# A new order of the first batch's spectral work on ScalarE and VectorE, with its 24 pairs loaded into places of their own

### Which function is being tuned?

```python
X = np.fft.rfft(x, axis=1)                       # x: 4 x 3008 x 256
Yr = Xr @ w_r - Xi @ w_i + b_r
Yi = Xr @ w_i + Xi @ w_r + b_i
Y = sign(Y) * maximum(abs(Y) - 0.01, 0)          # real and imaginary part alone
y = np.fft.irfft(Y, n=3008, axis=1)
h = y.reshape(12032, 256) @ w_in                 # 256 x 2048
out = (maximum(h, 0) + alpha * minimum(h, 0)) @ w_out
```

### Which lines change?

Pairs 0 to 23 get a place each, in memory that the later weight chunks take afterwards, and a semaphore each, and their loads wait for no product. Table 1 is issued behind pairs 0 to 3, table 2 behind pairs 4 to 6. ScalarE and VectorE run one plain loop over the pairs, without the separate last two rounds. In it the next spectrum (of pair p + 2) stands behind find_above(p) on ScalarE and behind shrink(p) on VectorE; copy_inv(p - 2) and the split of an inverse table stand behind split_shrunk(p), and the table's split comes one pair later. TensorE's order is as before.

```diff
+        with nc.sbuf_tensor("first_pairs", [P, 2, 4 * DIM * CHUNKS // 2], F32) as held:
+            first_pairs = held
         wout_hi, wout_lo = (sb(f"wout_{h}", [P, CHUNKS, 2, DIM], F32R) for h in ("hi", "lo"))
...
+        def pair_place(p):
+            if p < PAIRS:
+                at = 2 * DIM + p % (PAIRS // 2) * DIM
+                return first_pairs[:, p // (PAIRS // 2), at:at + DIM]
+            return pair_raw[:, p % 4, :]
+
+        def pair_arrived(eng, p):
+            if p < PAIRS:
+                eng.wait_ge(first_loaded[p], 16)
+            else:
+                eng.wait_ge(pair_loaded[p % 4], 16 * ((p - PAIRS) // 4 + 1))
...
                 if p >= PAIRS + 4:
                     sp.wait_ge(pair_lo_done, p - PAIRS - 3)
-                elif p >= 4:
-                    sp.wait_ge(spec_mm, p - 3)
...
-                sp.dma_start(pair_raw[:, p % 4, :], fwd_pairs[g, :, j, :]).then_inc(pair_loaded[p % 4], 16)
+                sp.dma_start(pair_place(p), fwd_pairs[g, :, j, :]).then_inc(first_loaded[p] if g == 0 else pair_loaded[p % 4], 16)
...
             for p in range(4):
                 load_pair(p)
-            for p in range(4, 6):
+            load_table(1)
+            for p in range(4, 7):
                 load_pair(p)
-            for t in (1, 2):
-                load_table(t)
+            load_table(2)
+            for p in range(7, 10):
+                load_pair(p)
...
             for k in range(-1, PAIRS + 2):
-                if k + 7 < PAIRS:
-                    load_pair(k + 7)
+                if k + 11 < PAIRS:
+                    load_pair(k + 11)
...
 # ScalarE
-            for k in range(-1, PAIRS - 1):
-                if k >= 3:
-                    copy_inv(k - 3)
-                split_spec(k + 1)
-                if k >= 1:
-                    find_above(k - 1)
-                if k >= 1:
-                    split_shrunk(k - 1)
-                if k >= 0 and k % 3 == 2 and k // 3 + 1 < GROUPS:
-                    split_itw(k // 3 + 1)
-            for p in (PAIRS - 2, PAIRS - 1):
+            for p in range(2):
+                split_spec(p)
+            for p in range(PAIRS):
                 find_above(p)
-                copy_inv(p - 2)
+                if p + 2 < PAIRS:
+                    split_spec(p + 2)
                 split_shrunk(p)
+                if p >= 2:
+                    copy_inv(p - 2)
+                if p % 3 == 2 and p // 3 + 1 < GROUPS:
+                    split_itw(p // 3 + 1)
...
 # VectorE
-            for k in range(-1, PAIRS - 1):
-                if k == 1:
-                    dve.wait_ge(bias_loaded, 32)
-                if k >= 1:
-                    add_bias(k - 1)
-                rest_spec(k + 1)
-                if k >= 1:
-                    shrink(k - 1)
-                if 1 <= k < PAIRS - 2:
-                    rest_shrunk(k - 1)
-                if k in (3, 5, 7, 9):
-                    split_ffw(0, (k - 3) // 2)
...
-            for p in (PAIRS - 2, PAIRS - 1):
+            for p in range(2):
+                rest_spec(p)
+            dve.wait_ge(bias_loaded, 32)
+            for p in range(PAIRS):
                 add_bias(p)
-                rest_shrunk(p - 1)
                 shrink(p)
-            rest_shrunk(PAIRS - 1)
+                if p + 2 < PAIRS:
+                    rest_spec(p + 2)
+                rest_shrunk(p)
+                if p in (2, 4, 6, 8):
+                    split_ffw(0, (p - 2) // 2)
+                if p in (10, 14):
+                    split_x(S_HEAD + (p - 10) // 4, False)
+                if p in (12, 16):
+                    rest_x(S_HEAD + (p - 12) // 4)
...
 # GpSimd
-            for k in range(-1, PAIRS - 1):
-                negate(k + 1)
-                if k >= 0 and k % 3 == 2 and k // 3 + 1 < GROUPS:
-                    rest_itw(k // 3 + 1)
+            for p in range(PAIRS):
+                negate(p)
+                if p >= 2 and (p - 2) % 3 == 2 and (p - 2) // 3 + 1 < GROUPS:
+                    rest_itw((p - 2) // 3 + 1)
```

More of the change, by code:

```diff
@@ L269, in mixer_kernel @@
         pair_loaded = [sem(f"pair_loaded_{k}") for k in range(4)]
+        first_loaded = [sem(f"first_loaded_{k}") for k in range(PAIRS)]
         inv_stored = [sem(f"inv_stored_{k}") for k in range(3)]
@@ L598, in forward2 @@
                         pe.wait_ge(table_loaded[p // 3], 16)
-                    pe.wait_ge(pair_loaded[p % 4], 16 * (p // 4 + 1))
+                    pair_arrived(pe, p)
                 else:
@@ L613, in forward2 @@
                     if p < PAIRS:
-                        mm = pe.matmul(both[:, 0:P], pair_raw[:, p % 4, d], table_place(p // 3)[:, 0, k * P:(k + 1) * P],
+                        mm = pe.matmul(both[:, 0:P], pair_place(p)[:, d], table_place(p // 3)[:, 0, k * P:(k + 1) * P],
                                        start=True, stop=True)
@@ L883, in split_pair @@
             def split_pair(p):
-                act.wait_ge(pair_loaded[p % 4], 16 * (p // 4 + 1))
+                pair_arrived(act, p)
                 act.wait_ge(spec_mm, p - 1)
```

### What did one profiled run look like?

The page is one execution under the profiler, slowest core; times in us unless marked ns, Lnnn a source line. Parts: engine busy times, 40 slices in busy tenths (PEclk is TensorE's granted clock), DMA queues, the critical chain, the costliest instruction groups (busy, mean ns, idle before and its releaser), DMA issues.

```text
span 1364.4 us, 21672 instructions
## 1 busy us (share of the span) xinstructions
PE 1353.9 (99%) x6955; PEld 1154.0 (85%) x6955; DVE 1010.1 (74%) x1858; ACT 753.6 (55%) x1678; POOL 314.3 (23%) x376
## 2 busy tenths in 40 slices
PE   9999999999999999999999999999999999999998
PEld 5988888888888888888888888888888888888887
DVE  6668789898766668989866668889886666566654
ACT  4666556666544556656644446666664444444433
POOL 2325423332102322323200332333220000000000
PEclk9999999999999999999999999999999999999999
DMA  7755523232121541322302332323211121102100
GB/s 257 203 168 184 147 66 82 58 90 65 38 58 55 144 112 57 95 68 64 81 28 51 100 112 70 85 64 92 74 43 44 28 50 39 25 27 50 28 16 16
DMA packets 172275, 106.85 MB, mean 78 GB/s; under 512 B 109406, under 2 KB 147978, under 8 KB 172162
## 3 DMA queue, kind: packets, MB, share of 16 engines
q1 hardware_dynamic: 169369, 101.68, 27.7%
q10 hardware_dynamic: 2521, 3.65, 0.8%
q0 software_dynamic: 272, 0.13, 0.1%
HBM read 67.92 MB, written 37.49 MB: 77 GB/s over the span
## 4 chain that ended last, share of the span: by engine, by line
PE 93%; DVE 3%; ACT 2%; issue 1%; DMA 1%; SPq 0%; POOL 0%; POOLq 0%; ACTq 0%; DVEq 0%
PE out_ps L567 38%; PE h_ps L567 38%; PE work_ps L567 11%; PE work_ps L694 2%; PE work_ps L618 2%; PE work_ps L696 1%; PE work_ps L619 1%; ACT above L943 1%; DVE shrunk L1177 1%; ACT shr_hi L949 0%; DVE x_lo L1104 0%; PE h_ps L782 0%; DVE x_hi L1112 0%; DVE biased L1169 0%; DMA tables<-in_twiddles_dram 0%
## 5 line engine op out<-in xcount | busy, mean ns | idle before, releaser
L975 ACT ACTIVATE rows<-h_ps 128x502 f32<-128x502 f32 (+1 forms) x384 | 225.7, 588 | 507.6 <-PE h_ps L567 507.6
L1208 DVE SCALAR_TENSOR_TENSOR g_raw<-rows,keep,h_ps 128x502 f32<-128x502 f32 (+1 forms) x384 | 280.2, 732 | 265.4 <-ACT rows L975 263.3
L567 PE MATMUL h_ps<-y_hi,win_hi 128*128 128x502 f32 (+1 forms) x768 | 299.9, 390 | 0.6 <-DVE y_lo L1104 0.4
L567 PE MATMUL h_ps<-y_lo,win_hi 128*128 128x502 f32 (+1 forms) x768 | 299.7, 390 | 0.0
L567 PE MATMUL h_ps<-y_hi,win_lo 128*128 128x502 f32 (+1 forms) x768 | 298.9, 389 | 0.0
L567 PE MATMUL out_ps<-g_hi,wout_hi 128*128 128x502 f32 (+1 forms) x736 | 292.5, 397 | 0.2 <-DVE g_lo L1104 0.2
L567 PE MATMUL out_ps<-g_hi,wout_lo 128*128 128x502 f32 (+1 forms) x736 | 287.4, 390 | 0.0
L567 PE MATMUL out_ps<-g_lo,wout_hi 128*128 128x502 f32 (+1 forms) x736 | 286.6, 389 | 0.0
L1104 DVE TENSOR_TENSOR g_lo<-g_raw,g_hi 128x502 fp32r<-128x502 f32 (+1 forms) x384 | 269.1, 701 | 1.8 <-ACT g_hi L984 1.4
L984 ACT ACTIVATE g_hi<-g_raw 128x502 fp32r<-128x502 f32 (+1 forms) x384 | 237.1, 617 | 6.6 <-DVE g_raw L1208 5.4
L567 PEld LDWEIGHTS h_ps<-y_hi,win_hi 128*128 128x128 f32 x768 | 145.0, 189 | 31.3 <-issue 1.5
(11 more groups left out here) (159 smaller groups left out, 2030.9 us busy)
## 6 DMA issues: line engine op xcount, KB each, us to landing
pair_raw<-fwd_scratch SPq DMA_DIRECT2D x96, 128.0 KB, 2.2
rows<-inv_scratch SPq DMA_DIRECT2D x61, 192.0 KB, 2.4
table<-in_twiddles_dram SPq DMA_DIRECT2D x24, 384.0 KB, 3.4
inv_scratch<-inv_sb SPq DMA_DIRECT2D x36, 256.0 KB, 2.2
x_raw<-in_x_dram SPq DMA_DIRECT2D x56, 160.0 KB
fwd_scratch<-staging SPq DMA_DIRECT2D x46, 192.0 KB, 2.1
inv_sb<-inv_scratch SPq DMA_DIRECT2D x122, 64.0 KB, 2.4
out_dram<-turned SPq DMA_DIRECT2D x120, 40.0 KB, 1.8
```

Of the source, the lines that this page charges most:

```text
L567: mm = pe.matmul(ps, lhs, rhs, start=(first and n == 0), stop=(last and n == len(terms) - 1), **kw)
L975: act.activation(negpart[:, q % 2, 0:size], h_ps[:, q % 2, 0:size], ACT.Relu, scale=-1.0).then_inc(negpart_done, 1)
L1208: dve.scalar_tensor_tensor(g_raw[:, q % 2, 0:size], negpart[:, q % 2, 0:size], keep[:, m:m + 1], h_ps[:, q % 2, 0:size], ALU.mult, ALU.add ...
```

### How long did it take before?

| | before |
|---|---|
| median of 3 runs | 1366.58 us |
| the profiled execution's own time | 1366.24 us |
| its span in the trace | 1364.4 us |
| TensorE busy, share of the span | 99% |
| VectorE busy | 74% |
| ScalarE busy | 55% |
| GpSimd busy | 23% |
| TensorE, 60 to 70 us | 9.76 us, 78 matmuls |
| TensorE, 40 to 50 us | 10.00 us, 87 matmuls |

### What did the forecast say?

The prediction took a ring over ScalarE and VectorE to bound the spectral stage, and TensorE everything behind 92 us. Its terms, -1.5 - 0.5 + 1.84, came to about -0.2 us: 1366.3 us, range 1364.3 to 1367.8.

### What happened to the run time?

Run time stayed within half a per cent, up by 0.17%.

The changed kernel takes 1368.22 us (median of 20 runs, 1367.46 to 1371.81) against 1366.32 us (20 runs, 1364.83 to 1368.23) for the kernel before: the ratio is 1.0017, with a 95% interval of 1.0011 to 1.0022. It is slower by about 1.9 us.

What follows compares the result with a forecast made beforehand.

Steps and rivals of the forecast that it cites:

- What bounds the stage: First batch's spectral stage: a ring over ScalarE and VectorE, hardly TensorE, sets the limit, at 2.27 us a round.
- Table 1 early: Stage start: table 1 issued ahead of pairs 4 to 6 removes TensorE's 1.25 us idle before pair 3's product; 1.5 us saved.
- The pairs' own places bring nothing more: Loads of the pairs: separate places save nothing further, since later loads are already ahead of their use.
- Steady rounds: Middle rounds: next spectrum fills the shrink's wait, the inverse table's split fits ScalarE's idle time; 0.5 us saved.
- Tail: Last two rounds: bias waits behind the preceding low part, so they cost 4.54 us instead of 2.70; 1.84 us lost.
- The way to the slower side: Stage end: late last inverse copies hold up stores and the first inverse products' loads, on top of the tail; 1368.5 us.

### Why was the prediction wrong?

The forecast was 1366.3 us, from -1.5 us for the earlier table, -0.5 us in the steady rounds and +1.84 us in the tail, the last two pairs (the sum of -0.16 us, from 1366.58 us, gives 1366.4). Measured was 1368.22 us, 1.9 us more than before, and outside the range of 1364.3 to 1367.8 us. That the change would stay within 0.2% had a chance of 0.83, and it did, with 0.17%.

**The main cause.** In the new order GpSimd's low part of an inverse table (1.0 us, once in three pairs) runs when VectorE does its shrink, and the shrink, which reads both of its inputs from SBUF (the memory for operands on the chip), takes up to 0.75 us instead of 0.42. The shrink lies in the ring that paces the stage: bias, shrink and low part on VectorE, above (the part of each value above the threshold) and high part on ScalarE, each behind the one before, and the next pair's bias behind the low part. So such a round (from one pair's bias to the next) grows, where nothing else is in it, from 2.24 to as much as 2.65 us. Of these 0.41 us the shrink itself is 0.31. Another 0.09 is the low part of the shrunk values (0.51 us instead of 0.42), which now starts just behind GpSimd's sign change of the spectrum. With the low parts of tables 2 to 7 (of 0 to 7, one for three pairs) cut to 8 of 128 columns the changed kernel's stage (bias of pair 0 to bias of pair 23) fell from 57.92 to 56.32 us, and the kernel's time to 1366.7 us. The same cut in the kernel before changed its stage by 0.11 us at most. Thus 1.6 us of loss are a collision that the new order makes: in the order of before, GpSimd's operation that started at 45.98 us ended at 47.15, just ahead of the shrink at 47.18. The lost tail cost 1.79 us without the collision (two rounds of 4.49 us in all, against 2.70), but this was in the forecast, with 1.84.

The Trainium skill, "SBUF — State Buffer", section "Who interferes with whom", says that VectorE and GpSimd share a pair of ports and that a VectorE instruction with two SBUF inputs contends with a GpSimd instruction that reads SBUF: the later one waits until the first is done. The trace agrees on which operations suffer, and on the later of the two being the one stretched: the shrink that started at 47.73 took 0.74 us under GpSimd's operation of 47.17 to 48.18, while the bias, which reads PSUM (where TensorE leaves its results) and one tile of SBUF, took 0.41 us at 55.17 under GpSimd's operation of 54.91 to 56.12. It does not bear out a wait to the very end of the first: that shrink ended at 48.47, 0.29 us behind GpSimd's end, where its work alone takes 0.42 us. No run here shows the ports themselves.

**Step by step.**

- *What bounds the stage.* Right. It was said that a ring of bias, above, shrink, high and low part paces it at 2.27 us a pair. In the changed kernel rounds without other work took 2.24 us, and VectorE's bias followed directly on the low part of the pair before.
- *Table 1 early, -1.5 us.* Right in size: bias 0 to bias 2 took 4.50 us instead of 6.00. With the new loads alone in the old order it was 4.85 us, so 1.15 us belong to the loads and 0.35 us to the order.
- *The pairs' own places bring nothing more.* Right: with the loads alone the steady rounds (bias 2 to bias 21) took 47.60 us against 47.61.
- *Steady rounds, -0.5 us.* This is the step that failed: they took 48.53 us instead of 47.61, +0.92. The saving counted was there: with GpSimd's low parts of tables 2 to 7 cut short they took 47.33 us, 0.28 us less than before. Table 1 was whole in that kernel, and its round took 2.43 us; at 2.24 us, as the round of pair 15 after the same cut, the saving would be 0.47 us, an estimate close to the forecast. What the sum left out was GpSimd: its operation was named nowhere, though the change puts the table's low part one sign change later in GpSimd's order, behind ScalarE's later split, and so under the shrink. That cost 1.20 us here.
- *Tail, +1.84 us.* It was said that two rounds at the ring's pace replace the old 2.70 us. They did, and the size was too small by 0.35 us: 4.89 us, +2.19. The missing part is the same collision, on pair 21's shrink (0.75 us); with it gone the two rounds took 4.49 us. The reason given, the lost overlap, covers only a part of the cost, as told below. The sum did not depend on it, as it set the ring's pace against the measured 2.70 us.
- *The way to the slower side.* It was said to be late copies that hold up stores and loads of the first inverse products. That did not happen: bias 23 to the first y_lo took 8.35 us against 8.34. Its time of 1368.5 us lies close to the measured one by chance.

**Taken together.** -1.50 at the start, -0.28 in the steady rounds and +1.79 in the tail (4.49 against 2.70) would be +0.01 us; the collision with tables 2 to 7 adds 1.60, and the stage grew by 1.61 us. The kernel's medians differ by 1.9 us; the 0.3 us between are within what the rest of the kernel varies by from profile to profile.

**What the tail hides.** Putting only the tail's overlap back brought 1.04 us, not the 1.8 expected. With the overlap back the last bias waited 0.45 us for TensorE, because the spectrum behind the shrink lets mixing of pair p + 2 start later. With the collision gone as well the two rounds still took 3.64 us, and with the spectrum early again (the spectrum of pair p + 2 ahead of the shrink of pair p, from p = 10 on) 3.09 us. So of the 1.79 us the overlap alone gives back 0.85 and the early spectrum 0.55: the order that is best for the ring takes TensorE's lead. The last 0.39 us to 2.70 were not tested by a run. In the traces they lie ahead of pair 23's spectrum, whose low part starts 0.78 us behind bias 21 instead of 0.37, while bias 23 follows 2.31 and 2.33 us later. ScalarE's split of the last inverse table (0.52 us), which the change puts one pair later, now stands directly ahead of it.

### What carries over to other kernels?

When work is reordered inside a ring, lay all engines' operations of one round on one time line, also those of engines with much idle time: GpSimd was busy 23% of the span (40% from 33 to 91 us) and still cost 1.6 us, as its operation had moved onto VectorE's shrink. No wait shows this. It is seen by comparing the durations of one operation over the rounds (0.42 against 0.75 us). Look at the drain of a loop by itself before folding it into the body: a pair took 1.35 us there and 2.24 us in the body. And take a change apart when it comes out near zero: the loads alone were worth 1.15 us of the stage, and the rest of the change hid that.

### What was not expected of the hardware?

The stretch depends on where the two operations meet: a shrink that starts 0.56 us into GpSimd's operation of 1.01 us takes 0.74 us; one that starts at 71.48, 0.80 us into such an operation, takes 0.49 us. GpSimd is stretched in turn: its sign change of the spectrum took 0.53 us in most rounds of before and 0.77 to 0.96 us in most rounds after, where it now starts just behind VectorE's low part of the shrunk values. The round did not show a cost of that: with the tables' work cut, rounds without other work stayed at 2.24 us with these sign changes at 0.77 to 0.78 us.

In these traces the one that starts second is stretched, and a few hundredths of a microsecond turn it round. The low part that started at 46.39, 0.03 us ahead of the sign change, took 0.43 us and the sign change 0.78; the one that started at 48.95, 0.06 us behind the sign change, took 0.51 us and the sign change 0.53. In the kernel before a shrink 0.03 us behind a sign change took 0.54 us (47.18), and in the kernel before with GpSimd's cut one that started 0.16 us behind it (78.05) took its plain 0.43 us, though the sign change ran on to 78.42.
